# Attention scores from unsplit float32 q and k in two row tiles of TensorE, with the bias made on GpSimd

## What was changed

Plain float32 products take q and k as they are. Head 0 lies on partitions 0 to 63, head 1 on 64 to 127, so the two heads are two row tiles of the array. Each head writes a PSUM bank of its own. The splits on ACT, DVE and POOL, their semaphores and half of the loads are gone; the bias goes to POOL, in one instruction for both heads. In the second half the transposes share banks 3 and 4 with the scores (each in its half of the bank) and so wait until `mask_min` has read the next round.

```diff
+            q_sb = [sb(f"q_sb{i}", [P, S]) for i in range(2)]
+            k_sb = [sb(f"k_sb{i}", [P, S]) for i in range(2)]
...
-        FIRST = -9
+        FIRST = -5
...
+        SCORE_BANKS = ([6, 0], [3])
+        OUT_BANKS = ([4, 5], [5])
+        def score_banks(half, a):
+            sets = SCORE_BANKS[half]
+            return banks[:, sets[a % len(sets)]:sets[a % len(sets)] + 2, 0:2 * WIN]
+        def transposed(half, a):
+            if half == 0:
+                return bank[2 + a % 2].rearrange("p (h k q) -> p h k q", h=2, k=2)
+            return banks[:, 3:5, 2 * WIN:4 * WIN].rearrange("p h (k q) -> p h k q", k=2)
...
             def qk_load(half, i, b):
-                n = pair_no(half, i, b)
-                sp.wait_ge(s_qlo, FROM + 2 * n - 2)
-                sp.wait_ge(s_klo, FROM + 2 * n - 2)
+                sp.wait_ge(s_sc, FROM + place(half, i, b * QT) - QT)
                 src = (2 * half + b) * KD + i
-                for base in (0, DH):
-                    sp.dma_start(q_raw[b][base:base + DH, :, :],
-                                 q_t[src].rearrange("h d s -> d h s")).then_inc(s_qk[b], 16)
-                    sp.dma_start(k_raw[b][base:base + DH, :, :],
-                                 k_t[src].rearrange("h d s -> d h s")).then_inc(s_qk[b], 16)
+                sp.dma_start(q_sb[b][:, :], q_t[src].rearrange("h d s -> (h d) s")).then_inc(s_qk[b], 16)
+                sp.dma_start(k_sb[b][:, :], k_t[src].rearrange("h d s -> (h d) s")).then_inc(s_qk[b], 16)
...
-            def k_lo(half, i, b, h):
+            def pair_bias(half, i, b):
+                pool.wait_ge(s_neg, FROM + place(half, i, b * QT) - QT)
+                pool.tensor_tensor(bias[b][:, :, :], relm[:, :].unsqueeze(1).broadcast_to([P, 2, 2 * WIN]),
+                                   slopes[:, bass.ds(2 * i, 2)].unsqueeze(2).broadcast_to([P, 2, 2 * WIN]),
+                                   ALU.mult).then_inc(s_bias, 1)
...
-            def q_hi(half, i, b):
...
-            def k_hi(half, i, b):
-            def q_lo(half, i, b, h):
-            def pair_bias(half, i, b):
...
             def scores(half, i, a):
                 if t == 0:
-                    pe.wait_ge(s_qlo, FROM + 2 * pair_no(half, i, b) + 2)
-                    pe.wait_ge(s_klo, FROM + 2 * pair_no(half, i, b) + 2)
+                    pe.wait_ge(s_qk[b], 32 * (half * KD + i + 1))
...
-                    for kk, first in ((k_hh, True), (k_ll, False)):
-                        ins = pe.matmul(ps_s[a % len(ps_s)][:, h * 2 * WIN + c.start:h * 2 * WIN + c.stop],
-                                        q_hl[b][:, h, Q0[t]:Q0[t] + P], kk[b][:, h, k0:k0 + w],
-                                        start=first, stop=not first)
+                    ins = pe.matmul(ps_s[:, h, c], q_sb[b][h * DH:(h + 1) * DH, Q0[t]:Q0[t] + P],
+                                    k_sb[b][h * DH:(h + 1) * DH, k0:k0 + w], start=True, stop=True)
...
             def transposes(half, i, a, buf):
                 pe.wait_ge(s_norm, FROM + place(half, i, a) + 1)
+                if half == 1:
+                    pe.wait_ge(s_neg, FROM + place(half, i, min(a + 2, ATT)))
...
                 if 0 <= f < FT:
+                    pe.wait_ge(s_neg, FROM + STEPS - 1)
                     up(0, 0, 0, range(KD - 1), [f])
...
+            pe.wait_ge(s_oc, FROM + 2 * PAIRS)
             for half in range(HALVES):
```

More of the change, by code:

```diff
@@ L83, in sem @@
             return ctx.enter_context(nc.semaphore(name))
-        bank = [ctx.enter_context(nc.psum_tensor(f"bank{i}", [P, 512], F32)) for i in range(8)]
+        banks = ctx.enter_context(nc.psum_tensor("banks", [P, 8, 512], F32))
+        bank = [banks[:, i, :] for i in range(8)]
         ps_h, ps_y = bank[6:8], bank[0:3]
@@ L195, in build @@
         s_v = [sem("s_v0"), sem("s_v1")]
[L196 to L199, removed]
         s_sc = sem("s_sc")
@@ L391, in _ @@
                     src = p * KD
[L392 to L396, removed]
+                    sp.dma_start(q_sb[p][:, :], q_t[src].rearrange("h d s -> (h d) s")).then_inc(s_qk[p], 16)
+                    sp.dma_start(k_sb[p][:, :], k_t[src].rearrange("h d s -> (h d) s")).then_inc(s_qk[p], 16)
                 if p in (2, 3):
@@ L498, in norm @@
                                    ALU.mult).then_inc(s_norm, 1)
+            pool.wait_ge(s_const, 3 + H)
+            pool.wait_ge(s_relm, 2)
+            for b in range(2):
+                pair_bias(0, 0, b)
             for v in range(FIRST, STEPS):
[L501 to L504, removed]
+                p = bias_at(v)
+                if p is not None:
+                    pair_bias(0, p // 2, p % 2)
                 j = v + LEAD_N
@@ L514, in expert @@
                     norm(1, e, a, pr[a % PR[1]])
-                    if a in (2, 3):
-                        k_lo(1, e, 1, a - 2)
-                    if a in (7, 8) and not last:
-                        k_lo(1, e + 1, 0, a - 7)
+                    if a == 1:
+                        pair_bias(1, e, 1)
+                    if a == 6 and not last:
+                        pair_bias(1, e + 1, 0)
+            pair_bias(1, 0, 0)
             zero(0)
@@ L561, in pT_copy @@
             def pT_copy(half, i, a):
-                ps_t = attention_banks(half)[1]
                 n = place(half, i, a)
@@ L622, in expert @@
                         pT_copy(1, e, a)
-                    if half == 0 and g == 2:
-                        q_hi(1, e, 1)
-                    if half == 0 and g == 7 and not last:
-                        q_hi(1, e + 1, 0)
                     if g % NB == 0 and (g // NB + 1 < NQ or not last or half == 0):
@@ L636, in _ @@
                     out_copy(0, *rounds(v))
-                p = pair_at(v, 1)
-                if p is not None:
-                    q_hi(*pair_of(p))
                 j = v + LEAD_T
@@ L708, in _ @@
         def _(dve):
-            for s_x in (s_wlo, s_qlo, s_acc, s_neg, s_hlo):
+            for s_x in (s_wlo, s_acc, s_neg, s_hlo):
                 dve.sem_inc(s_x, FROM)
@@ L825, in expert @@
                         pT_copy(1, e, a)
-                    if half == 0 and g in (2, 7) and (g == 2 or not last):
-                        ne, b = (e, 1) if g == 2 else (e + 1, 0)
-                        k_hi(1, ne, b)
-                        pair_bias(1, ne, b)
-                        q_lo(1, ne, b, 0)
-                        q_lo(1, ne, b, 1)
                     if g % NB == 0 and (g // NB + 1 < NQ or not last or half == 0):
@@ L850, in _ @@
                     mask_min(0, *rounds(j))
-                p = pair_at(v, 1)
-                if p is not None:
-                    k_hi(*pair_of(p))
-                p = pair_at(v, 2)
-                if p is not None:
-                    q_lo(*pair_of(p), 0)
-                p = pair_at(v, 3)
-                if p is not None:
-                    pair_bias(*pair_of(p))
-                    q_lo(*pair_of(p), 1)
                 j = v + LEAD_T
```

65 lines of the change are left out of this document (16 added, 49 removed).

## The program it belongs to

```python
# q, k, v: (4, 8, 576, 64) float32; window 128, causal, a linear bias per head
scores = scale * np.matmul(q, k.transpose(0, 1, 3, 2))
bias = slopes[:, None, None] * (-np.abs(rel).astype(np.float32))[None, :, :]
mask = (rel >= 0) & (rel < window)
scores = np.where(mask, scores + bias[None], -1000000000.0)
scores = scores - np.max(scores, axis=-1, keepdims=True)
attn = np.exp(scores)
attn = attn / (np.sum(attn, axis=-1, keepdims=True) + 1e-09)
x = np.matmul(attn, v)                     # then heads side by side: 2304 x 512
# first mixture: 4 experts, all tokens, weighted by p
for e in range(4):
    out += p[:, e:e + 1] * (np.maximum(x @ w1[e], 0.0) @ w2[e])   # 512 -> 1024 -> 512
# second mixture: 8 experts on 32 slots, weighted by softmaxes of out @ phi
```

## The kernel as it stood

| what | us |
|---|---|
| median of 3 runs (1067.20 to 1068.12) | 1067.69 |
| span of the profiled execution | 1063.8 |
| attention of the first half, to the first step of the experts | 0 to 127 |
| experts on the first half, with the second half's attention | 127 to 584 |
| experts on the second half | 588 to 974 |
| second mixture | 974 to 1064 |

### One profiled run, no edit

How to read it: one execution, slowest core, us unless ns; L and a number is a source line. 1 busy time by engine, 2 the same in 40 slices (tenths; PEclk the granted TensorE clock), 3 DMA queues, 4 the chain that set the end, 5 groups by cost and what they waited for, 6 DMA issues and landing times.

```text
span 1063.8 us, 16309 instructions
## 1 busy us (share of the span) xinstructions
PE 1012.7 (95%) x5823; PEld 867.9 (82%) x5823; DVE 607.0 (57%) x1210; ACT 315.9 (30%) x729; POOL 149.8 (14%) x139
## 2 busy tenths in 40 slices
PE   5866999999999999999999999999999999999896
PEld 5655788889888988888888899999999999998532
DVE  5899576645766575646656544445554444444512
ACT  3766523323333223322334211222112211121312
POOL 4656411100211021201111100000000000000000
PEclk7988999999999999999999999999999999999998
DMA  9744333113310313111112711111111111025596
GB/s 215 187 115 100 101 84 86 54 47 93 84 54 0 113 44 80 39 54 41 40 40 91 308 40 40 40 39 39 39 47 62 49 39 41 1 79 205 217 383 244
DMA packets 61438, 97.71 MB, mean 92 GB/s; under 512 B 5312, under 2 KB 33984, under 8 KB 61392
## 3 DMA queue, kind: packets, MB, share of 16 engines
q1 hardware_dynamic: 59248, 88.65, 27.3%
q0 software_dynamic: 2144, 8.45, 2.0%
HBM read 92.38 MB, written 4.72 MB: 91 GB/s over the span
## 4 chain that ended last, share of the span: by engine, by line
PE 88%; DVE 7%; issue 2%; ACT 1%; DMA 1%; SPq 0%; DVEq 0%; ACTq 0%
PE bank L1059 37%; PE bank L1076 37%; PE bank L992 4%; PE bank L1038 3%; PE bank L1017 2%; DVE q_hl L735 1%; PE bank L1204 1%; PE bank L1231 1%; DVE neg_s L755 1%; DMA out<-slot_odd 1%; DVE bias L742 1%; PE bank L1130 1%; DVE pT L775 1%; DMA k_raw<-k_t 1%; ACT pr L556 0%
## 5 line engine op out<-in xcount | busy, mean ns | idle before, releaser
L1059 PE MATMUL bank<-xT_hi,w_hi 128*128 128x384 f32 x768 | 259.0, 337 | 1.3 <-DVE h_lo L801 1.2
L801 DVE SCALAR_TENSOR_TENSOR h_lo<-bank,h_hi 128x384 fp32r<-128x384 f32 x192 | 105.7, 557 | 269.1 <-ACT h_hi L609 265.8
L811 DVE SCALAR_TENSOR_TENSOR acc<-bank,prob,acc 128x512 f32<-128x512 f32 x288 | 208.7, 747 | 86.4 <-PE bank L1076 86.1
L1059 PE MATMUL bank<-xT_hi,w_lo 128*128 128x384 f32 x768 | 257.5, 335 | 0.0
L1059 PE MATMUL bank<-xT_lo,w_hi 128*128 128x384 f32 x768 | 257.1, 335 | 0.0
L1076 PE MATMUL bank<-w_hi,h_hi 128*128 128x512 f32 x576 | 228.1, 396 | 0.0
L1076 PE MATMUL bank<-w_hi,h_lo 128*128 128x512 f32 x576 | 225.6, 392 | 0.0
L1076 PE MATMUL bank<-w_lo,h_hi 128*128 128x512 f32 x576 | 225.3, 391 | 0.0
L609 ACT ACTIVATE h_hi<-bank 128x384 fp32r<-128x384 f32 x192 | 92.5, 489 | 378.3 <-PE bank L1059 377.7
L1059 PEld LDWEIGHTS bank<-xT_hi,w_hi 128*128 128x128 f32 x768 | 144.3, 188 | 5.2 <-DVE h_lo L801 1.6
L1059 PEld LDWEIGHTS bank<-xT_lo,w_hi 128*128 128x128 f32 x768 | 144.3, 188 | 1.8
(11 more groups left out here) (121 smaller groups left out, 746.3 us busy)
## 6 DMA issues: line engine op xcount, KB each, us to landing
w_raw<-w SPq DMA_DIRECT2D x64, 512.0 KB, 4.4
q_raw<-q_t SPq DMA_DIRECT2D x32, 288.0 KB, 5.4
k_raw<-k_t SPq DMA_DIRECT2D x32, 288.0 KB, 6.0
slot_early<-m2w POOLq DMA_DIRECT2D x4, 2048.0 KB, 15.0
slot_early<-m2w SPq DMA_DIRECT2D x4, 2048.0 KB, 13.2
out<-slot_odd SPq DMA_DIRECT2D x9, 512.0 KB, 5.0
v_sb<-v_n SPq DMA_DIRECT2D x16, 256.0 KB, 2.8
v_sb<-v_n SPq DMA_DIRECT2D x16, 128.0 KB, 2.7
```

Source lines behind the costliest of these rows:

```text
L801: dve.scalar_tensor_tensor(h_lo[g % 2][:, f, :], ps_h[f][:, 0:TB], 0.0, h_hi[g % 2][:, f, :].bitcast(F32), ALU.max, ALU.subtract).then_inc ...
L811: dve.scalar_tensor_tensor(acc[:, tile, :], ps_y[tt][:, :], prob[:, tile, bass.ds(e, 1)], acc[:, tile, :], ALU.mult, ALU.add).then_inc(s_a ...
L1059: ins = pe.matmul(ps_h[f][:, 0:TB], wp[u % 2][:, k, f * P:(f + 1) * P], xp[:, k, b * TB:(b + 1) * TB], start=k == 0 and n == 0, stop=k == ...
```

## Expected

It took DVE to bound the first half's attention and TensorE the experts' loop. Start −5.2, fill −2.5, pairs −19 and loop +6 summed to −20.7 us: span 1043.1, plus 3.9 outside it, 1047.0 us; range 1039 to 1060.

## Timing with the edit

New time over old: 0.9743, so faster.

| what | before | after |
|---|---|---|
| median | 1067.45 us (4 runs, 1065.74 to 1068.12) | 1039.43 us (4 runs, 1037.49 to 1041.05) |
| profiled execution, its time and its span | span 1063.8 us | 1038.81 us, span 1036.9 us |
| first scores start | 13.85 | 8.73 |
| first step of the experts | 127.08 | 93.68 |
| experts on the first half | 127.08 to 588.03: 460.95 | 93.68 to 561.29: 467.61 |

The ratio is 0.9743, with 0.9730 to 0.9755 as its interval: faster, by 28 us. The first 94 us of the new kernel hold the whole gain, 33.4 us of span; 6.7 us of it are paid back in the experts' loop.

The account below looks back on a forecast made before the run.

Parts of the forecast that it names:

- The start: First scores begin at 8.6 us instead of 13.85, after the 46 warm-up products on TensorE's queue; −5.2 us.
- The fill: First five rounds of the first stage: scores follow a busy TensorE instead of running at half clock; −2.5 us (0 to −4).
- The pair: First stage: a pair takes 9.0 us (bounds 8.5 and 10.2), 2.4 less for each of 8 pairs; −19 us.
- The pairs with the long jobs: First stage: gain well beyond the 8.5 us bound as long weights and x jobs fall into DVE's slack; chance 0.04.
- The experts' loop: First half's experts, TensorE saturated: tiling switches around the scores cost about 0.20 us each; +6 us.
- Rival 1: Scores: row tiles do not run side by side; loop +21.4 us with switches, result 1072 to 1079; chance 0.12.
- Rival 2: First stage: POOL's bias products stretch DVE's small instructions; +8.6 us, 1056; chance 0.14 together with Rival 3 and Rival 4.
- Rival 3: q and k loads become the wait, their buffers being held longer; +8 us, 1055; chance 0.14 with Rival 2 and Rival 4.
- Rival 4: First stage: TensorE stays at half clock; +8 to +12 us, 1055 to 1059; chance 0.14 with Rival 2 and Rival 3.

Follow-up runs that it names:

- e6: The changed kernel with 16 warm-up products at the start in place of 46; 1035.84 us.
- e4: The changed kernel with a copy and two subtractions on unread data put back on DVE in each first-stage pair; 1056.14 us.
- e3: The changed kernel with the new products in the first half only; the second half keeps the split float32r products; 1031.41 us.
- e2: The changed kernel with each head's q zero-padded on the other head's partitions, so products take all 128 rows; 1048.15 us.
- e1: The changed kernel with both heads' q and k on partitions 0 to 63, one row tile, so not side by side; 1093.58 us.
- e5: The changed kernel with the bias back on DVE instead of POOL; 1039.14 us.
- e8: e1 with four idle full-array transposes ahead of each round's scores from the 21st on, in the first half; 1071.71 us.
- e10: e3 (46 warm-up products) with 17 idle full-array products added around the weights' work; 1033.55 us.
- e9: e3 with 16 warm-up products in place of 46 and 17 idle full-array products around the weights' work; 1029.94 us.

## Looking back

### Why the prediction held, and where it was off

The forecast was 1047.0 us, the result 1039.43, only 0.4 us inside the low end of the range of 1039 to 1060; the gain was 28 us where 20.7 were forecast. Its mechanism was the right one, and the size of the pair was not. The span by the prediction's own terms, from the start of the first scores of each pair (before: 13.85, 23.53, 58.31, 101.77 for pairs 0, 1, 4 and 7; after: 8.73, 13.33, 39.15, 71.67), to the experts at 127.08 and 93.68:

| term | forecast | measured |
|---|---|---|
| first scores earlier | −5.2 | −5.1 |
| pair 0: the fill, −2.5, and a pair's −2.4 | −4.9 | 4.60 − 9.68 = −5.1 |
| pairs 1 to 3 | −7.2 | 25.82 − 34.78 = −9.0 |
| pairs 4 to 6 | −7.2 | 32.52 − 43.46 = −10.9 |
| pair 7 and the way to the experts | −2.4 | 22.01 − 25.31 = −3.3 |
| experts' loop | +6 | +6.7 |
| what follows | 0 | −0.2 |
| sum, span | −20.7 (its pairs rounded to −19) | −26.9 |

- **The start** was right, for the reason given: the warm-up products on TensorE's own queue, not the loads, set it. q and k take 2.8 and 3.4 us from issue to landing where q took 5.4. e6 shows that the queue was the limit, since with fewer of them the scores start at 5.53.
- **The fill** came out right together with pair 0's own share, −5.1 for −4.9; no run tells the two apart. At full clock the eight first instructions take 0.88 us instead of 2.09.
- **The pair** was the step that failed, by size. I took 9.0, between a lower bound of 8.5 and an upper one of 10.2, because "DVE needs 8.07 of the same time". That 8.07 was what remained of a chain after subtracting the conversions, and I read it as work. DVE's own busy time in a pair is 6.51 us. Nearly all of the difference of 1.56 is found in the pair of before: DVE's records fill 10.83 of its 11.41 us, so 0.6 were idle, and one of the records is a step of `inverse` on 128x2 numbers that stands for 1.11 us while the chain is on TensorE, where the same line takes 0.16 to 0.40 at its other places:

```profile
54.63 1.11 DVE L766 TENSOR_SCALAR rsum<-rsum 128x2 f32<-128x2 f32 x1
```

After the change the longest of them in a pair takes 0.40. An engine with 6.5 us in 8.5 doesn't hold the other up. The term by TensorE's rows, 7.8 plus 0.7 of switches, gives 8.5, and 8.50 was measured; that the digits agree is in part luck, since TensorE's own work is 8.26 of it and the other 0.24 is the wait for ACT's `pT_copy`, which the sum did not have. e4 confirms the other direction: 10.5 with work of the conversions' size back.
- **The pairs with the long jobs.** Pairs 4 to 6 carry the splitting of weights and of x on DVE. They gained 3.6 us each instead of 2.4. The prediction had this as a case with a chance of 0.04, by which those jobs fall into DVE's slack, and priced the forecast without it. It should have been part of the forecast: the trace of before already had pairs of 16.05, 13.36 and 14.05 us there. With the ballast of e4 these three pairs are 7.3 us longer than without, 7.3 of the 10.9 us that the change takes from them, so DVE's work sets most of it. The clock has a part that no run separates: it was 0.68, 1.00 and 0.83 in the three pairs before and is 0.75, 1.00 and 1.00 now.
- **The experts' loop** was right, +6.7 for +6. The seam has the 0.65 us and the longer first `up` that were named (0.63, and 0.28 for 0.18). e3 takes exactly these 6.7 us back; e2 against e1 gives 0.2 us a round for the switches. The Trainium skill's page "TensorEngine Tiling (Array Packing)", Key Properties, which says that a change of mode drains the engine, agrees; the runs put about 0.2 us on it.
- **Rival 1** fell at its root, with starts 6 or 7 ns apart. Its price in the loop, +15.4, was confirmed by e1 (15.2). As a whole it was priced too low: e1 came to 1093.58, not 1072 to 1079, because of the clock. The Trainium skill's page "TensorE: Matmul & The Clock Gate", Part 3, has row tiles start 4 ns apart; here it is 6 or 7, for plain float32 products.
- **Rival 2** fell with e5. **Rival 3**: no wait of TensorE on `q_sb` or `k_sb` stands in the chain of the first stage or among its largest waits. **Rival 4** happened in small: the clock is 0.76 from 44 to 56 us (0.50 from 44 to 48), and nowhere else at half for long.
- **Three of its figures** do not come out as it says and moved nothing: with 0.17 a switch its loop is +5.4 and not +5.3; two pairs at half clock would be +17 and not +8 to +12 (e1's pairs went from 10.1 to 18.4, +8.3 each); and the bias on POOL takes 1.29 us, not the 1.07 of `norm`.

### What to carry to other kernels

Ask for each stage which engine is busy and which only waits. Subtracting an edit from a chain leaves waits as well as work, and a single record can hold a wait too, so take the remaining engine's busy time, less such records, as the floor, and take the new bound from the rows of the engine that is late next. Work removed from an engine beside the bound pays where that engine is the bound, and a change that pays in one stage may cost in another: the same edit gave 33 us in the attention by itself and took 7 in the loop where TensorE is full, and the version that has it in the attention by itself only is 8 us faster than the change and 36 faster than the kernel before. A switch of TensorE's tiling costs about 0.2 us, so it is to be counted wherever the engine has no idle time.

### What the runs showed of the hardware

- **A busy TensorE at half clock.** In e1 the granted clock stayed at 0.50 (1.2 GHz) in each stretch read from 56 to 118 us, while TensorE was busy for 12.00 of 12, 15.00 of 15 and 13.00 of 13 us; before the pause at 45 us the same work ran at 1.00 (2.4 GHz). Its scores use 64 of the 128 rows, one head after the other. It was 1.00 again from 122 us, behind the first `up` products. With zeros in the other rows (e2) the clock came back by 50 us after a like pause, and with four idle full-array products a round and a shorter pause (e8) it stayed at 1.00. The Trainium skill's page "TensorE: Matmul & The Clock Gate", Part 1, has the clock follow how busy TensorE has been recently; here a TensorE with no idle time in its records did not get its full clock back. What in the other products makes the difference is not settled by these runs; that there is one is shown by e2 and e8 against e1.
- **A plain float32 product in row tiles.** Two heads side by side take 0.63 us for 256 columns with one switch, against 1.05 in one tile.
- **The bias on GpSimd** (L485) takes 1293 ns for 128x512, where `norm`, also 128x512, takes 1058; why was not looked into. On DVE it took 454 ns for 128x256 in e5 and 695 in the kernel before.
- **Idle products at half clock** cost twice: in e10 twelve took 2.7 us, in e9 at full clock 1.4.
